# First and last expert of a token-routed layer run in half tiles, one sequence apart

### What is the reference?

```python
# 1. decayed linear attention, 8 heads of 64
state = gamma * state + outer(k[t], v[t]);  y[t] = scale * q[t] @ state
# 2. one expert of 8 for each token (D = 512, F = 1024)
fresh_e = argmax(logits[b, s])
e = fresh_e if s == 0 or local_gate[b, s] < 0.5 else prev_e
out[b, s] = p[e] * (relu(x[b, s] @ w1[e]) @ w2[e])
# 3. four causal attention experts of width 64, top 2 of them weighted and summed
out += mask * w * (softmax(causal(q @ k.T)) @ v @ wo[e])
```

### What does the change do?

Expert 0 and expert 7 leave the loop over experts. There are now nine units (NU = 9): unit 0 is the rest of expert 0, units 1 to 6 are experts 1 to 6 in tiles of 256, units 7 and 8 are expert 7's tokens of sequence 0 and of sequence 1; units 0, 7 and 8 run in tiles of 128. The first half tile of expert 0 takes rows 0 to 127 of its region, which hold tokens of sequence 0 alone (the count is raised to at least 128 between the sequences), and is run by code of its own, spread between the last routing steps; its weights are fetched during blocks 4 to 11, and their low parts are made by GpSimd. In a half tile the token rows are the stationary side of the first product and 512 weight columns stream; the hidden rows come out by token and are turned by transposes. Outputs are kept in two arrays, one for each sequence; each tile is stored into both, that of unit 8 into the second alone. The gather of sequence 0 waits for the outputs up to unit 7, that of sequence 1 for all. The array's unwritten rows are cleared by GpSimd behind the scatters, no longer on the load queue.

```diff
-MAXT = (B * S) // TILE
+NU = E + 1
+SPLIT = E - 1
+MAXT = (B * S - P) // P
-GROUPS = ((0, 2), (2, 4), (4, 6), (6, 8), (8, 10), (10, 11), (11, 12))
+GROUPS = ((0, 2), (2, 4), (4, 6), (6, 8), (8, 9), (9, 10), (10, 11), (11, 12))
+SECOND = 3
+LOW_BEFORE = {0: (0,), 1: (1,), 2: (2, 3, 4), 3: (5,), 4: (6,), 5: (7,)}
+def tile_rows(u):
+    return P if u in (0, NU - 2, NU - 1) else TILE
...
 # SyncE
             for i in range(2, NB):
                 load_turned(i)
                 load_plain(i)
-            for q in range(4):
-                load_w1(0, q)
-            for g in range(E, MAX_TILES):
-                sp.dma_start(rows(ys, g * TILE, TILE)..., zero[:, :]).then_inc(ey_stored, 16)
-            for s in range(XRING):
-                sp.wait_ge(scattered[s], 16 * NB // XRING)
-            sp.dma_start(xr[:, :, :], rows(xs, 0, TILE)...).then_inc(first_tile_in, 16)
+                if 4 <= i < 8:
+                    load_w1(0, i - 4)
+                if i >= 8:
+                    sp.wait_ge(w_lo, i - 7)
+                    load_w2(0, i - 8)
+            for j in range(C):
+                sp.wait_ge(scattered[j], 16)
+            sp.dma_start(xr[:, 0, :], rows(xs, 0, P)).then_inc(first_tile_in, 16)
+            for q in range(4):
+                sp.wait_ge(w_lo, 4 + q + 1)
+                load_w1(1, q)
+            for j in range(C, NB):
+                sp.wait_ge(scattered[j], 16)
+            sp.wait_ge(tileT_done, 2)
+            sp.dma_start(xr[:, 0, :], rows(xs, P, P)).then_inc(second_tile_in, 16)
             sp.wait_ge(pads_ready, 1)
             # zeros behind the tokens of expert 0 -> first_padded
...
 # GpSimd
             for g, (a, z) in enumerate(GROUPS):
+                for q in LOW_BEFORE.get(g, ()):
+                    lo(q % 4, (w1h, w2h)[q // 4], (w1l, w2l)[q // 4], q // 4)
                 pool.wait_ge(pos_ready, g + 1)
                 # scatters of the group
+            for k in range(4):
+                pool.dma_start(rows(ys[0], S + k * 2 * CLEAR, 2 * CLEAR)..., zero[0:CLEAR, :]).then_inc(ys_cleared, 16)
+            pool.dma_start(rows(ys[1], B * S, P), zero[:, 0:D]).then_inc(ys_cleared, 16)
             pool.wait_ge(pads_ready, 1)
-            pool.wait_ge(first_tile_in, 16)
+            pool.wait_ge(second_tile_in, 16)
             pool.wait_ge(first_padded, 16)
             pool.wait_ge(route_ready, 1)
             # for each unit: pad(u + 1), then its tiles' loads
...
-            pool.wait_ge(all_stored, 1)
+            pool.wait_ge(ey_stored, 32 * tb + 32)
+            pool.sem_inc(all_stored, 1)
+            pool.wait_ge(all_stored, 1)
             gather(0)
+            pool.wait_ge(ey_stored, 32 * tb + 16 * nt + 32)
+            pool.sem_inc(all_stored, 1)
+            pool.wait_ge(all_stored, 2)
             gather(1)
...
 # ScalarE
+            def half_hidden(g, m):
+                for f in range(2):
+                    act.wait_ge(h_done, 4 * g + 2 * f + 2)
+                    act.activation(hs[:, f * D:(f + 1) * D], bank[:, f, :], ACT.Relu).then_inc(hs_ready, 1)
+                for f in range(2):
+                    act.wait_ge(hT_done, 2 * m + f + 1)
+                    act.activation(hh[:, 4 * f:4 * f + 4, 0:P], bank[:, 2 + f, :]..., ACT.Copy).then_inc(hh_ready, 2)
+            last_out = half_loop(NU - 2, ys)
             # m2h, woh, identr, causalr
+            last_out()
+            last_out = half_loop(NU - 1, ys[1:])
+            last_out()
...
 # TensorE
+            pe.wait_ge(xh_ready, 2)
             turn_fresh(last_g - 1)
+            first_h(0, 3)
             rows_and_gates(NB - 1)
             turn_places(last_g - 2)
+            first_h(3, 11)
             turn_fresh(last_g)
             turn_places(last_g - 1)
+            first_h(11, 17)
             turn_places(last_g)
             # the counts
+            first_h(17, 6 * DC)
+            turn_hidden(0)
+            pe.wait_ge(route_ready, 1)
+            half_y(0, 0, range(0, 6))
+            pe.wait_ge(second_tile_in, 16)
+            pe.wait_ge(xrow_ready, NB)
+            turn_half(1, 4)
+            half_y(0, 0, range(6, FB))
+            def half_loop(u, e):
+                tb, nt = loop_of(u)
+                mb = half_base(pe, u)
+                with pe.Fori(0, nt) as j:
+                    g = pe.snap(tb + j)
+                    pe.wait_ge(w_lo, 8 * e + 4)
+                    pe.wait_ge(xl_ready, 2 * g + 2)
+                    for f in range(2):
+                        for kind in range(3):
+                            for dc in range(DC):
+                                last = half_h(kind, f, dc)
+                        last.then_inc(h_done, 2)
+                    pe.wait_ge(tile_in, 16 * g)
+                    turn_tile()
+                    turn_hidden(mb + j)
+                    pe.wait_ge(ey_ready, 2 * g)
+                    half_y(e, g, range(FB))
+            half_loop(0, 0)
             # experts 1 to 6, tiles of 256, as before
+            half_loop(NU - 2, E - 1)
+            half_loop(NU - 1, E - 1)
```

More of the change, by code:

```diff
@@ L24 @@
 TH = TILE // P
-MAXT = (B * S) // TILE
-MAX_TILES = (B * S + (E - 1) * (TILE - 1)) // TILE + 1
+NU = E + 1
+SPLIT = E - 1
+MAXT = (B * S - P) // P
+MAX_TILES = 1 + NU + (B * S) // P
 REGION = B * S + TILE
+HALVES = S + TILE
+SORTED = SPLIT * REGION + 2 * HALVES
+ZEROED = P + TILE
+READ = B * S + P
+KEPT = READ + TILE
 E2, HD2 = 4, 64
@@ L47 @@
 C_EBASE = C_DESC + E
[L48 to L55, removed]
+C_CARRY = C_EBASE + B
+C_FLOOR = C_CARRY + 1
+C_TIE = C_FLOOR + 1
+C_PICK = C_TIE + E2 * E2
+C_LAST = C_PICK + 1 + E
+C_MID = C_LAST + NU
+C_TABLE = C_MID + NU
+K_THR = 0
+K_NEXTA = K_THR + NU * MAXT
+K_NEXTB = K_NEXTA + NU * MAXT
+K_ROWB = K_NEXTB + NU * MAXT
+K_PADMIN = K_ROWB + NU
+K_OUT = K_PADMIN + NU
+K_N = K_OUT + NU
+C_N = C_TABLE + K_N
 L_CAUSAL, L_KD, L_CG = 0, P, P + H
 L_N = L_CG + HP
-R_NT, R_TB, R_PAD, R_NEXT = 0, E, 2 * E, 3 * E
-R_N = R_NEXT + E * MAXT
+R_NT, R_TB, R_PB, R_OUT, R_NEXT = 0, NU, 2 * NU, 3 * NU, 4 * NU
+R_N = R_NEXT + NU * MAXT
+def tile_rows(u):
+    return P if u in (0, NU - 2, NU - 1) else TILE
 def shape_constants():
@@ L84, in shape_constants @@
     small[:, C_DESC:C_DESC + E] = E - np.arange(E)
-    small[:E, C_EBASE] = np.arange(E) * REGION
+    small[:E, C_EBASE:C_EBASE + B] = (np.arange(E) * REGION)[:, None]
+    small[SPLIT, C_EBASE + 1] += HALVES
+    small[:SPLIT, C_CARRY] = 1.0
+    small[0, C_FLOOR] = P
+    for u in range(NU - 2):
+        small[u, C_LAST + u] = 1.0
+    small[SPLIT, C_MID + NU - 2] = 1.0
+    small[SPLIT, C_LAST + NU - 1] = 1.0
     small[:E, C_PICK] = 1.0
@@ L88, in shape_constants @@
     small[:, C_TIE:C_TIE + E2 * E2] = (np.arange(E2)[None, :] < np.arange(E2)[:, None]).reshape(-1)
[L89 to L96, removed]
+    first = np.zeros((NU, 1))
+    first[0] = P
+    thr = first + np.array([tile_rows(u) for u in range(NU)])[:, None] * (np.arange(MAXT)[None, :] + 1)
+    base = np.concatenate([np.arange(E) * REGION, [SPLIT * REGION + HALVES]])[:, None]
+    after = np.concatenate([base[1:], base[-1:]])
+    table = small[:, C_TABLE:]
+    table[:, K_THR:K_THR + NU * MAXT] = thr.reshape(-1)
+    table[:, K_NEXTA:K_NEXTA + NU * MAXT] = (base + thr - after).reshape(-1)
+    table[:, K_NEXTB:K_NEXTB + NU * MAXT] = (after + 0 * thr).reshape(-1)
+    table[:, K_ROWB:K_ROWB + NU] = base.reshape(-1)
+    table[:, K_PADMIN] = ZEROED
+    table[:, K_OUT:K_OUT + NU] = first.reshape(-1)
     return decay.astype(np.float32), small.astype(np.float32)
@@ L104, in build_kernel @@
 def build_kernel(nc, qT, kT, kR, vR, wgate, w1, w2, w2nd, wo, decay, small, out):
-    xs = nc.dram_tensor("tokens_by_expert", (E * REGION, D), F32).ap()
-    ys = nc.dram_tensor("outputs_by_expert", (MAX_TILES * TILE, D), F32).ap()
+    xs = nc.dram_tensor("tokens_by_expert", (SORTED, D), F32).ap()
+    ys = [nc.dram_tensor(f"outputs_by_expert{b}", (KEPT, D), F32).ap() for b in range(B)]
     with ExitStack() as ctx:
@@ L135, in build_kernel @@
         route_i = sb("route_i", [1, R_N], I32)
-        pad_i = sb("pad_i", [1, E], I32)
+        pad_f = sb("pad_f", [1, NU])
+        pad_i = sb("pad_i", [1, NU], I32)
         route_f = sb("route_f", [1, R_N])
-        count_row = sb("count_row", [1, 2 * E])
-        over = sb("over", [1, E * MAXT])
+        count_row = sb("count_row", [1, NU])
+        upto = sb("upto", [1, 2 * NU])
+        over = sb("over", [1, NU * MAXT])
+        delta_row = sb("delta_row", [1, NU])
         ones = sb("ones", [E, GMAX * P])
@@ L164, in build_kernel @@
         post = sb("post", [E, 2, GMAX * P])
+        cnt_mid = sb("cnt_mid", [E, 1])
+        cnt_next = sb("cnt_next", [E, 1])
         posi = sb("posi", [P, NB], I32)
@@ L265, in r_col, with half_base @@
             return route_i[0:1, bass.ds(c, 1)]
+        def half_base(eng, u):
+            if u == 0:
+                return 1
+            before = eng.value_load(r_col(R_TB + 1), min_val=2, max_val=MAX_TILES - 1)
+            if u == NU - 2:
```

(193 more changed lines are left out.)

135 lines of the change are left out of this document (76 added, 59 removed).

### Where does the old version spend its time?

The page is one execution under the profiler, slowest core; times in us unless marked ns, Lnnn a source line. Parts: engine busy times, 40 slices in busy tenths (PEclk is TensorE's granted clock), DMA queues, the critical chain, the costliest instruction groups (busy, mean ns, idle before and its releaser), DMA issues.

```text
span 446.9 us, 9466 instructions
## 1 busy us (share of the span) xinstructions
PE 406.4 (91%) x3212; PEld 364.1 (81%) x3213; DVE 256.1 (57%) x493; ACT 220.7 (49%) x459; POOL 78.6 (18%) x100
## 2 busy tenths in 40 slices
PE   1999996399999999999999998399899899989987
PEld 1888884297989999998989896399888789978775
DVE  1488888775474746464646464236777531676740
ACT  2455544154455546464545454134566552466643
POOL 1001222011010101010000000640188400025330
PEclk9999998589999999999999999689999999999999
DMA  7867797777977676777766930552200021220003
GB/s 257 282 209 243 247 320 289 248 253 253 289 256 239 238 257 239 267 234 245 243 216 235 317 153 23 148 159 71 72 2 2 0 95 49 70 70 0 0 0 141
DMA packets 32392, 77.47 MB, mean 173 GB/s; under 512 B 3824, under 2 KB 4080, under 8 KB 32368
## 3 DMA queue, kind: packets, MB, share of 16 engines
q1 hardware_dynamic: 25840, 58.28, 39.9%
q0 software_dynamic: 4224, 14.68, 9.4%
q10 hardware_dynamic: 2304, 4.20, 2.5%
HBM read 56.17 MB, written 17.83 MB: 166 GB/s over the span
## 4 chain that ended last, share of the span: by engine, by line
PE 75%; issue 10%; DMA 6%; DVE 3%; POOL 2%; ACT 2%; SPq 1%; POOLq 1%; ACTq 0%; DVEq 0%
PE bank L1214 7%; PE bank L1212 7%; PE bank L1213 7%; PE bank L1199 6%; PE bank L1198 6%; PE bank L1197 6%; PE bank L1316 5%; PE bank L1301 4%; PE bank L1283 3%; PE bank L1287 3%; PE bank L1258 3%; PE bank L1257 3%; PE bank L1259 3%; POOL tokens_by_expert L444 2%; DMA tokens_by_expert<-zero 2%
## 5 line engine op out<-in xcount | busy, mean ns | idle before, releaser
L1197 PE MATMUL bank<-xh,w1h 128*128 128x256 f32 x256 | 73.4, 287 | 0.9 <-DVE xl L880 0.9
L1198 PE MATMUL bank<-xl,w1h 128*128 128x256 f32 x256 | 73.2, 286 | 0.0
L1199 PE MATMUL bank<-xh,w1l 128*128 128x256 f32 x256 | 73.2, 286 | 0.0
L874 DVE TENSOR_TENSOR w2l<-raw,w2h 128x1024 fp32r<-128x1024 f32 x32 | 37.2, 1222 | 43.5 <-ACT w2h L554 41.3
L554 ACT ACTIVATE w2h<-raw 128x1024 fp32r<-128x1024 f32 x32 | 31.9, 1051 | 49.0 <-PE bank L1214 45.5
L1197 PEld LDWEIGHTS bank<-xh,w1h 128*128 128x128 f32 x256 | 49.9, 195 | 1.3 <-DVE xl L880 1.0
L1212 PE MATMUL bank<-w2h,hh 128*128 128x512 f32 x128 | 50.6, 395 | 0.0
L1198 PEld LDWEIGHTS bank<-xl,w1h 128*128 128x128 f32 x256 | 50.0, 195 | 0.3
L1214 PE MATMUL bank<-w2h,hl 128*128 128x512 f32 x128 | 50.0, 390 | 0.0
L1213 PE MATMUL bank<-w2l,hh 128*128 128x512 f32 x128 | 49.9, 390 | 0.0
L1199 PEld LDWEIGHTS bank<-xh,w1l 128*128 128x128 f32 x256 | 49.9, 195 | 0.0
(11 more groups left out here) (156 smaller groups left out, 858.4 us busy)
## 6 DMA issues: line engine op xcount, KB each, us to landing
raw<-in_w SPq DMA_DIRECT2D x64, 512.0 KB, 6.1
tokens_by_expert<-zero POOLq DMA_DIRECT2D x8, 512.0 KB, 6.1
xr<-tokens_by_expert POOLq DMA_DIRECT2D x8, 512.0 KB, 4.1
outputs_by_expert<-ysb ACTq DMA_DIRECT2D x16, 256.0 KB, 6.0
kt_in<-in_kT SPq DMA_DIRECT2D x12, 256.0 KB, 4.7
q_in<-in_qT SPq DMA_DIRECT2D x12, 256.0 KB, 3.3
v_in<-in_vR SPq DMA_DIRECT2D x12, 256.0 KB, 4.6
out<-osb SPq DMA_DIRECT2D x12, 256.0 KB, 2.0
```

The lines of the kernel that those rows point to most:

```text
L874: dve.tensor_tensor(part(low), raw[:, q, :], part(high).bitcast(F32), ALU.subtract).then_inc(w_lo, 1)
L1197: pe.matmul(to, w1h[:, dc, at], xh[:, dc, :], start=(dc == 0), stop=False)
L1198: pe.matmul(to, w1h[:, dc, at], xl[:, dc, :], start=False, stop=False)
L1199: last = pe.matmul(to, w1l[:, dc, at], xh[:, dc, :], start=False, stop=(dc == DC - 1))
```

### What were the times without the change?

| | |
|---|---|
| measured time, median of 3 | 447.2 us |
| profiled execution | 448.47 us, span 446.9 us |
| mean granted TensorE clock | 0.969 |
| TensorE busy | 406.4 us (91%) |
| VectorE, ScalarE, GpSimd busy | 256.1, 220.7, 78.6 us |
| DMA | 77.47 MB, mean 173 GB/s |
| first layer and routing | about 0 to 79 us |
| experts' products | about 88 to 278 us |
| third layer | about 278 to 447 us |

### What happened to the run time?

The kernel now needs 3.4% more time.

| | before | after |
|---|---|---|
| time, median of 10 runs each | 447.68 us | 462.94 us |
| lowest to highest | 445.6 to 449.18 | 462.05 to 464.34 |
| span of the profiled execution | 446.9 us | 461.4 us |
| TensorE busy, mean granted clock | 406.4 us, 0.969 | 416.1 us, 0.970 |
| GpSimd busy | 78.6 us | 102.0 us |

The change made the kernel slower: ratio 1.0343, 95% interval 1.032 to 1.0366. No unit needed an extra half tile: GpSimd loads nine tiles for nine units, one each.

The account below looks back on a forecast made before the run. TensorE was taken to bound the kernel; 2 us before expert 1 plus 6 us before the next layer minus 1.5 us for weights gave 6.5 us saved, so 440.7 us, 8 times in 10 between 433.5 and 449.

Parts of the forecast that it names:

- The weights among the routing: During routing: fetching and splitting expert 0's weights there, with GpSimd's subtractions perhaps holding up scatters, costs 1.5 us.
- The half tile of expert 0 under the routing: Before expert 1: about 11 us of work moves under routing, but expert 1's tile still lands at 102.6 us; gain 2 us.
- From the landing of that tile to expert 1: Between expert 1's tile landing and its start: TensorE needs 8.2 us instead of 11.6, 3.4 us less, half clock takes 1.4 back.
- The early gather: Ahead of the next layer's first transposes: sequence 0 is stored and gathered during the last half tile, removing the 7.7 us wait.
- The low clock at the start of the third layer: After that wait: clock of 0.68 over 10.2 us cost 3.3 us, of which 2.5 is taken as regained.
- Two half tiles: At expert 7: each half tile adds about 2 us, for its hidden transposes and the wait for their copies.
- the second place: TensorE's standstill before the next layer's first transposes: wait and low clock regained, less the half tiles' cost, net 6 us.
- It ends slower if expert 0's rest or expert 7 in one sequence has over 128 tokens: Each such case runs one more half tile, about 13 us, time about 454 us; chance of slower 0.17.

### Why was the prediction wrong?

**The main cause.** GpSimd's eight subtractions, which make the low parts of expert 0's weights during the routing, held up VectorE's operations with two inputs in SBUF. With memsets of the same tiles in their place, which keep GpSimd busy for 15.2 us instead of 18.9 but read nothing, the kernel fell from 462.94 to 453.53 us, so the subtractions cost 9.4 of the 15.3 us. Seven VectorE operations with two inputs in SBUF went on until the subtraction that they met ended, or a little longer: one that sets 128 values took 1.72 us instead of 0.16, one scan 2.26 instead of 0.47. They lie on the path of the routing, where each step waits for the one ahead, and together they took 9.9 us more; the last scatter was issued 9.9 us later (88.35 us, before 78.41). The SBUF page of the Trainium skill (SBUF — State Buffer, Who interferes with whom) says that a VectorE instruction with two SBUF inputs contends with a GpSimd instruction that reads SBUF and not with one that only writes it; the trace agrees on both sides, with 1.72 and 2.26 us under subtractions and 0.16 and 0.47 us in the run with memsets.

**The second cause.** The prediction had no wait between expert 0 and expert 1. There was one of 6.2 us, and behind it 2.0 us lost to a lower clock (0.84 over 13.7 us, before 1.00 over 11.7). TensorE waited for a copy of VectorE that stood behind the softmax steps; these waited for ScalarE's Exp, and that was queued behind the output of the very tile whose last product TensorE had just issued. With that copy alone moved ahead of the low weight parts the wait fell to 0.8 us and the time to 455.49 us, 7.5 less. With both causes taken out the kernel took 446.96 us, level with the one before (ratio 0.9982, 0.9947 to 1.0018).

So of the 22.2 us between the predicted 440.7 and the measured 462.94, 16.0 are these two costs; the other 6.3 are gains that did not come even without them.

Point by point:

- *The weights among the routing cost 1.5 us.* This is the step that failed: the subtractions alone cost 9.4. The prediction named GpSimd's subtractions, but as something that holds up scatters, and put what they do to VectorE at nothing. Fetching and splitting the weights in itself cost nothing that shows: in the run with memsets, where both stay, the last scatter was issued at 78.65 us, before the change at 78.41.
- *The half tile of expert 0 under the routing brings only 2 us, since the tile of expert 1 hangs on a chain of zeros that the change keeps.* The mechanism was right, and the gain was smaller still. With both causes removed that tile landed at 104.8 us, before the change at 102.6, and expert 1 started 0.2 us earlier than before (114.37 and 114.54). Half of expert 0's products were moved, and the wait moved behind them.
- *From the landing of that tile to expert 1 it takes 8.2 us, before 11.6.* This step failed too, by the second cause: it took 15.1 us (before 11.9), since the copy and its wait stood at nothing in it. With memsets and the copy moved ahead it took 9.6 (104.79 to 114.37), and at its end TensorE waited 0.8 us for low parts of expert 1's weights.
- *The early gather takes the 7.7 us wait ahead of the third layer's first transposes away (the prediction says second layer).* Right: from the last output copy to the third layer's first copy it is 1.2 us, before 8.8. With the gather put back behind all outputs, and the half tiles kept, TensorE waited 7.9 us there again; the time of that one run rose by 9.9, of which 7.7 lie in this gap.
- *The low clock at the start of the third layer gives back 2.5 us.* From the third layer's first copy to the end the kernel gained 0.6. TensorE then waits 2.2 us for VectorE's scaling of gathered rows, and the granted clock from 300.6 to 312 us is 0.85.
- *Two half tiles cost 4 us over a whole one.* They cost 5.7 (40.9 us from expert 6's transposes to the last output copy, before 35.2). One of the items that the sum lacked: in the first half tile ScalarE splits four blocks of weights (3.9 us) before it reads the hidden rows, and TensorE waits 0.7 us there. Net the second place brought 2.4 us, not 6.
- *It ends slower if expert 0's rest or expert 7 in one sequence has over 128 tokens.* It ended slower for another reason; every unit had one tile.

### What carries over to other kernels?

Before work is moved to an idle GpSimd, look at what VectorE does meanwhile: here an operation with two SBUF inputs that met a reading GpSimd instruction showed in the profile as a longer VectorE operation, not as a wait, and it ended with the GpSimd one or up to 0.6 us behind it. When work is pulled ahead to fill a wait, follow what the next stage hangs on: here it hung on a chain of transfers and on a copy that had had slack, and the wait only moved. Two changes that each gain and lose are told apart by taking out one suspected cost at a time.

### What did the runs show of the hardware?

- A GpSimd subtraction of two 128x1024 fp32 tiles took 2.37 us and held VectorE's operations with two SBUF inputs, one of 128 values among them (1.72 us instead of 0.16), until it ended; one that had begun 0.3 us before the subtraction kept its 0.46 us. VectorE's operations with one input in PSUM kept their length under a subtraction (a scan 0.46 us).
- A 128x1024 GpSimd memset took 0.95 us and held none of the operations with two SBUF inputs, but it held one of a single 128x8 tensor with two scalars for each partition: 0.94 us where 0.29 is usual, ended 0.02 us behind the memset.
- Three VectorE instruction forms were held: the two-tensor operation (1.93 us where 0.43 is usual), the scan (2.26, 0.47) and the operation of two tensors and a scalar (2.68, 0.47).
- A TensorE wait of 6.2 us was followed by a granted clock of 0.84 over the next products, which took 13.7 us instead of 11.7; after a wait of 0.8 us the same products took 11.8 us at 1.00.
